# Linear attention and two gated feed-forward layers in one program: r and k turned on VectorE, token blocks of 256 and 512, loops unrolled

### Which function is being tuned?

```python
for t in range(S):                                   # attention, per batch and head
    kt, vt, rt = (k[:, :, t], v[:, :, t], r[:, :, t])
    cur = np.einsum('bhd,bhe->bhde', u[None] * kt, vt)
    y[:, :, t] = np.einsum('bhd,bhde->bhe', rt, state + cur)
    state = w[None, :, :, None] * state + np.einsum('bhd,bhe->bhde', kt, vt)
...
x = attn_out.transpose(0, 2, 1, 3).reshape(B * S, H * D)      # 3072 x 384
xn = x / np.sqrt(np.mean(x * x, axis=-1, keepdims=True) + 1e-06) * rms_g
g = xn @ w_gate                                               # layer 1, 384 -> 1536 -> 384
x = (g * (1.0 / (1.0 + np.exp(-g)))) * (xn @ w_val) @ w_out
x = (1.0 / (1.0 + np.exp(-(x @ w_gate2)))) * (x @ w_val2) @ w_out2   # layer 2, same shapes
```

### What was edited?

r and k are loaded twice: in rows, and as blocks of which VectorE's 32 x 32 transposes make the turned form; the decay is then multiplied onto the turned form (`decay_r` on GpSimd, `decay_k` on GpSimd or VectorE). ScalarE copies the two heads' turned r into a tile that is zero elsewhere (`spread`), and one product of 128 x 128 by 256 columns gives both heads' scores, in place of two products on 64 rows each; one VectorE operation masks both. TensorE's transposes of r and k are gone, as are the warm-up products beside the early units. Layer 1 has blocks of 256, 256 and then five of 512 tokens, layer 2 six of 512. The lead has 11 units; block 0 carries 8 units in its 12 steps, and the five blocks after it up to 16 each, so some steps have two. Four weight slices instead of two are staged for layer 1; every third slice's low part is made by VectorE and the others by GpSimd. All loops are unrolled.

```diff
-TB = 384
-UNIT_LEAD = NF + 3
+SIZES = [2, 2, 4, 4, 4, 4, 4]
+CB2 = 4
+LEAD = 11
+STAGES1 = 4
...
+            def blocks(tile, dst):
+                return dve.transpose(dst.rearrange("p a (i s) -> p a s i", s=SUB),
+                                     tile.rearrange("p a (s d) -> p a s d", s=SUB)[:, :, :, 0:32])
+            def turn_k(c):
+                dve.wait_ge(arr_k_in, 64 * (c + 1))
+                if c >= 2:
+                    dve.wait_ge(attended, PAIRS * (c - 1))
+                blocks(arr_k_of(c), kT[:, c % 2, :, :]).then_inc(k_blocks, 1)
...
+            def decay_r(c):
+                pool.wait_ge(r_blocks, c + 1)
+                pool.wait_ge(r_pow_done, PAIRS)
+                pool.tensor_tensor(rT[:, c % 2, :, :], rT[:, c % 2, :, :], r_pow[:, :, :], ALU.mult).then_inc(rT_done, 1)
...
+            def spread(a):
...
+                act.copy(bd[0:D, s, 0:P], rT[0:D, c % 2, p, :])
+                act.copy(bd[HP:HP + D, s, P:2 * P], rT[HP:HP + D, c % 2, p, :]).then_inc(bd_done, 1)
...
-                for e in range(2):
-                    last = dve.tensor_tensor(scoreT[:, s, e, :], scores_of(i, a, e), mask, ALU.mult)
-                last.then_inc(masked, 1)
+                dve.tensor_tensor(scoreT[:, s, :, :], scores_bank(a)[:, 0:2 * P].rearrange("p (e t) -> p e t", e=2),
+                                  mask.unsqueeze(1).broadcast_to([P, 2, P]), ALU.mult).then_inc(masked, 1)
...
-                for e in range(2):
-                    rows = slice(e * HP, (e + 1) * HP)
-                    last = pe.matmul(scores_of(i, a, e), kr[rows, 0:P], kr[rows, P:2 * P],
-                                     start=True, stop=True, skip_group_check=True)
+                pe.matmul(scores_bank(a)[:, 0:2 * P], kT[:, c % 2, p, :], bd[:, s, :],
+                          start=True, stop=True, skip_group_check=True).then_inc(scores_done, 1)
...
-                if early(i, a):
-                    warm_up(1, increment_of(i, a)[:, 0:2 * D], ident, ident[:, 0:2 * D])
...
+            def weights_lo(f):                      # VectorE; f = 1, 4, 7, 10
+                dve.wait_ge(whi_done, f + 1)
+                dve.tensor_tensor(w_lo[:, f, :], stage1[f % STAGES1], w_hi[:, f, :].bitcast(f32),
+                                  ALU.subtract).then_inc(wlo_dve, 1)
...
+            def step(n):                            # TensorE
+                us = UNITS_OF[n]
+                gate(n)
+                if us:
+                    scores(us[0])
+                value(n)
+                if us:
+                    attend(us[0])
+                    grow(us[0])
+                for c in TURNS_OF[n]:
+                    turn_input(c)
+                if us[1:]:
+                    scores(us[1])
                 if n >= 1:
+                    down(n - 1)
+                if us[1:]:
+                    attend(us[1])
+                    grow(us[1])
```

More of the change, by code:

```diff
@@ L42, with unit_table, turn_table, block_of @@
 GT = 8
-FIRST_HEADS = (slice(0, 2), slice(2, 4), slice(4, H))
-WARM_UP = 10
-WCH = 9 * P
+WCH = 9 * P
+SUB = 4
+FINE = 8
+RUN = SUB * D
+ROWS_A = (3 * D + 32, 3 * D + 16)
+SIZES = [2, 2, 4, 4, 4, 4, 4]
+FIRST = [sum(SIZES[:j]) for j in range(len(SIZES))]
+NB1 = len(SIZES)
+CB2 = 4
+NB2 = NC // CB2
+N1 = NF * NB1
+NSTEP = N1 + NF * NB2
+RING = 8
+BLOCK_OF = [j for j, s in enumerate(SIZES) for _ in range(s)]
+LEAD = 11
+WARM_UP = 10
+STAGES1 = 4
+def unit_table():
+    table = [[] for _ in range(NSTEP)]
+    count = PAIRS * SIZES[1]
+    for k in range(count):
+        table[(2 * k + 1) * NF // (2 * count)].append(LEAD + k)
+    a = LEAD + count
+    for j in range(1, NB1):
+        for k in range(PAIRS * 4):
+            if a < UNITS:
+                table[NF * j + k * NF // (PAIRS * 4)].append(a)
+                a += 1
+    return table
+UNITS_OF = unit_table()
+STEP_OF = {a: n for n, us in enumerate(UNITS_OF) for a in us}
+def turn_table():
+    table = [[] for _ in range(NSTEP)]
+    for c in range(2, NC):
+        n = STEP_OF[PAIRS * c + PAIRS - 1] + 1
+        while len(UNITS_OF[n]) > 1:
+            n += 1
+        table[n].append(c)
+    return table
+TURNS_OF = turn_table()
+def block_of(n):
+    return n // NF if n < N1 else NB1 + (n - N1) // NF
+def width(n):
+    return P * (SIZES[n // NF] if n < N1 else CB2)
+def ring_start(j):
+    return P * (FIRST[j] % RING if j < NB1 else CB2 * ((j - NB1) % 2))
+def on_dve(f):
+    return f % 3 == 1
+def updates_before(a):
+    return (CS - 1) * PAIRS * (a // (CS * PAIRS)) + min(a % (CS * PAIRS), (CS - 1) * PAIRS)
+def carries(a):
+    return 0 < (a // PAIRS) % CS < CS - 1
+def carries_before(a):
+    return (CS - 2) * PAIRS * (a // (CS * PAIRS)) + min(max(a % (CS * PAIRS) - PAIRS, 0), (CS - 2) * PAIRS)
 def fused_attention_ffn(nc, r, k, v, w, u, rms_g, w1, w2, consts, out):
@@ L227, in slices_split_at @@
[L227 to L257, removed]
+        def heads(ap):
+            return ap.rearrange("p (h d) -> p h d", h=H)
@@ new lines, in pair_cols, with is_first, is_final, early @@
+        def pair_cols(pair):
+            return slice(2 * pair * D, 2 * (pair + 1) * D)
+        def is_first(c):
+            return c % CS == 0
+        def is_final(c):
+            return c % CS == CS - 1
+        def early(a):
+            return a < LEAD
+        def scores_bank(a):
+            return up[0] if early(a) and a % 2 else ps_s
+        def increment_of(a):
+            return up[1 + a % 2][:, 0:2 * D] if early(a) else ps_y[:, DM:DM + 2 * D]
+        def output_bank(c):
+            return acc[1 + c % 2] if early(PAIRS * c + PAIRS - 1) else ps_y
@@ new lines, in natural, with load_blocks @@
+        def natural(src, c):
+            return chunk_of(src, c).rearrange("h t d -> t h d")
+        def load_blocks(queue, tile, src, c, loaded):
+            for e in range(2):
+                for q in range(2):
+                    rows = chunk_of(src, c)[e::2, :, :].rearrange("a (i s) d -> i a (s d)", s=SUB)
+                    n = ROWS_A[q]
+                    p0 = 32 * (2 * e + q)
+                    queue.dma_start(tile[p0:p0 + 32, :, 0:n], rows[:, :, 32 * q:32 * q + n]).then_inc(loaded, 16)
@@ L271, in needs_general, with wait_lo1 @@
+        def wait_lo1(engine, f):
+            if on_dve(f):
+                engine.wait_ge(wlo_dve, sum(on_dve(g) for g in range(f + 1)))
+            else:
+                engine.wait_ge(wlo_pool, sum(not on_dve(g) for g in range(f + 1)))
         def needs_general(engine):
@@ L310, in _ @@
-            load_chunk(sp, 0, 3)
[L312 to L315, removed]
-            with sp.Fori(0, B - 2) as i:
-                for c in range(8, 8 + CS):
-                    load_chunk(sp, i, c)
-            for c in range(8 + (B - 2) * CS, NC):
-                load_chunk(sp, 0, c)
-            sp.wait_ge(y_done, NC)
+            blocks_k(0)
@@ new lines, in _ @@
+            rows_v(0)
+            rows_k(0)
+            rows_v(1)
+            rows_k(1)
+            blocks_k(1)
+            sp.dma_start(g_all[:, :], rms_g.partition_broadcast(P)).then_inc(wide_in, 16)
+            weights1(0)
+            weights1(1)
+            blocks_r(1)
+            blocks_k(2)
+            blocks_r(2)
+            weights1(2)
+            weights1(3)
+            rows_v(2)
+            rows_k(2)
+            rows_r(2)
+            weights1(4)
+            weights1(5)
@@ L322, in _ @@
+            blocks_k(3)
+            blocks_r(3)
+            rows_v(3)
+            rows_k(3)
+            weights1(6)
+            weights1(7)
+            rows_r(3)
+            weights1(8)
+            blocks_k(4)
+            rows_v(4)
+            weights1(9)
+            rows_r(4)
+            rows_k(4)
+            blocks_r(4)
+            weights1(10)
+            weights1(11)
+            for c in range(5, NC):
+                chunk(c)
+            sp.wait_ge(attended, UNITS)
             for f in range(NF):
-                load_weights(sp, 1, f)
+                weights2(f)
@@ L324, in _ @@
             sp.wait_ge(xs_turned, NC)
-            sp.dma_start(y[0:1, :], w.rearrange("(a h) d -> a (h d)", a=1)).then_inc(row_in, 16)
-            def store(i, j):
-                sp.wait_ge(acc_read, NB + 2 * i + j + 1)
-                rows = out.rearrange("(n s p) d -> n p s d", s=CB, p=P)[bass.ds(2 * i + j, 1), :, :, :].rearrange("n p s d -> (n p) s d")
-                sp.dma_start(rows, raw[:, j % 2, :].rearrange("p (s n) -> p s n", s=CB)).then_inc(stored[j % 2], 16)
-            with sp.Fori(0, NB // 2 - 1) as i:
-                for j in range(2):
-                    store(i, j)
@@ L344, in _ @@
-            sp.wait_ge(stored[1], 16 * (NB // 2 - 1) + 16 * CB)
+            sp.dma_start(u_all[0:1, :], w.rearrange("(a h) d -> a (h d)", a=1)).then_inc(row_in, 16)
+            for j in range(NB2 - 1):
+                sp.wait_ge(acc_taken, NB1 + j + 1)
+                sp.wait_ge(acc_taken_dve, j + 1)
+                t0 = CB2 * j * P
```

(238 more changed lines are left out.)

1053 lines of the change are left out of this document (482 added, 571 removed).

### What did one profiled run look like?

The page is one execution under the profiler, slowest core; times in us unless marked ns, Lnnn a source line. Parts: engine busy times, 40 slices in busy tenths (PEclk is TensorE's granted clock), DMA queues, the critical chain, the costliest instruction groups (busy, mean ns, idle before and its releaser), DMA issues.

```text
span 1127.9 us, 17409 instructions
## 1 busy us (share of the span) xinstructions
PE 1110.7 (98%) x6604; PEld 1062.5 (94%) x6604; DVE 449.5 (40%) x1017; ACT 307.8 (27%) x651; POOL 227.5 (20%) x226
## 2 busy tenths in 40 slices
PE   8999999999999999999999999999999999999997
PEld 7889899999899998999999999999999999999997
DVE  4655455554555554555543332222222222222221
ACT  2124322222222222222222443222222222222222
POOL 4545622222222222222210462010101010101000
PEclk7579999999999999999999999999999999999999
DMA  7204211111111111111101240000000000000000
GB/s 158 71 22 120 70 22 22 22 22 23 23 23 35 30 22 24 22 22 22 22 1 43 78 129 5 1 22 1 22 1 22 3 19 5 16 9 12 14 8 24
DMA packets 101701, 34.69 MB, mean 31 GB/s; under 512 B 76657, under 2 KB 101618, under 8 KB 101618
## 3 DMA queue, kind: packets, MB, share of 16 engines
q1 hardware_dynamic: 101618, 33.57, 12.0%
HBM read 28.84 MB, written 4.72 MB: 30 GB/s over the span
## 4 chain that ended last, share of the span: by engine, by line
PE 96%; DVE 2%; issue 1%; ACT 0%; DMA 0%; POOL 0%; SPq 0%; DVEq 0%; ACTq 0%
PE up L974 55%; PE acc L1017 26%; PE ps_t L923 3%; PE ps_y L952 3%; PE ps_y L955 1%; PE ps_y L948 1%; PE ps_t L911 1%; PE ps_t L912 1%; PE up L1041 1%; PE acc L952 1%; PE up L955 1%; DVE y L731 1%; PE ps_t L965 1%; PE up L923 0%; DVE x_lo L737 0%
## 5 line engine op out<-in xcount | busy, mean ns | idle before, releaser
L974 PE MATMUL up<-x_hi,w_hi 128*128 128x384 f32 x1152 | 402.9, 350 | 0.7 <-DVE x_lo L737 0.7
L974 PE MATMUL up<-x_lo,w_hi 128*128 128x384 f32 x1152 | 387.4, 336 | 0.0
L974 PE MATMUL up<-x_hi,w_lo 128*128 128x384 f32 x1152 | 387.1, 336 | 0.0
L751 DVE TENSOR_TENSOR hid<-up,hid 128x384 f32<-128x384 f32 x192 | 107.1, 558 | 353.9 <-PE up L974 353.9
L974 PEld LDWEIGHTS up<-x_hi,w_hi 128*128 128x128 f32 x1152 | 216.8, 188 | 11.0 <-DVE x_lo L737 1.1
L974 PEld LDWEIGHTS up<-x_lo,w_hi 128*128 128x128 f32 x1152 | 217.4, 189 | 0.0
L974 PEld LDWEIGHTS up<-x_hi,w_lo 128*128 128x128 f32 x1152 | 217.0, 188 | 0.0
L545 ACT CAST h_hi<-hid 128x384 fp32r<-128x384 f32 x192 | 98.8, 514 | 384.6 <-DVE hid L751 384.6
L539 ACT ACTIVATE hid<-up 128x384 f32<-128x384 f32 x192 | 94.6, 493 | 261.9 <-PE up L974 261.9
L756 DVE TENSOR_TENSOR h_lo<-hid,h_hi 128x384 fp32r<-128x384 f32 x192 | 122.5, 638 | 73.3 <-ACT h_hi L545 71.5
L1017 PE MATMUL acc<-h_hi,w_hi 128*128 128x384 f32 x288 | 103.4, 359 | 0.0
(11 more groups left out here) (141 smaller groups left out, 1269.1 us busy)
## 6 DMA issues: line engine op xcount, KB each, us to landing
raw<-in_r SPq DMA_DIRECT2D x22, 192.0 KB, 2.8
raw<-in_k SPq DMA_DIRECT2D x22, 192.0 KB, 3.4
raw<-in_v SPq DMA_DIRECT2D x22, 192.0 KB, 3.6
out<-raw SPq DMA_DIRECT2D x7, 576.0 KB, 3.0
y<-in_moe_w_gate SPq DMA_DIRECT2D x12, 192.0 KB, 2.7
y<-in_moe_w_val SPq DMA_DIRECT2D x12, 192.0 KB, 3.1
y<-in_moe_w_out SPq DMA_DIRECT2D x12, 192.0 KB, 3.4
raw<-in_moe_w_gate SPq DMA_DIRECT2D x12, 192.0 KB, 2.6
```

The lines of the kernel that those rows point to most:

```text
L751: dve.tensor_tensor(hid[:, n % 2, :], up[(2 * n + 1) % 3][:, 0:TB], hid[:, n % 2, :], ALU.mult).then_inc(hid_done, 1)
L974: last = pe.matmul(out_ap, lhs, rhs, start=(done == 0), stop=(done == total - 1))
```

### How fast was the old version?

| quantity | before |
|---|---|
| timed, 3 runs | median 1111.63 us (1110.02 to 1129.47) |
| span of the profiled execution | 1127.9 us |
| TensorE busy | 1110.7 us, 98% of the span |
| VectorE busy | 449.5 us, 40% |
| ScalarE busy | 307.8 us, 27% |
| GpSimd busy | 227.5 us, 20% |
| moved by DMA | 34.69 MB, 101,701 packets |

### What did the forecast say?

The prediction took the kernel to be bound by TensorE from end to end and summed 1111.6 - 18 + 6 - 10 - 10 + 3 to about 1082 us, range 1060 to 1104.

### Faster or slower?

Run time went up by 2.9%.

| | before | after |
|---|---|---|
| timed median | 1111.97 us (1110.02 to 1129.47, 4 runs) | 1142.40 us (1140.95 to 1144.34, 4 runs) |
| span of the trace | 1127.9 us; a second trace 1110.7 us | 1139.2 us |
| TensorE busy | 1110.7 us, 98% of the span | 1069.9 us, 94% |
| VectorE busy | 449.5 us | 476.6 us |
| moved by DMA | 34.69 MB | 51.06 MB |

The ratio is 1.0291, 95% interval 1.0268 to 1.0314: slower (the two medians of the table alone give 1.0274).

What follows compares the result with a forecast made beforehand.

Steps and rivals of the forecast that it cites:

- The transposes and scores: Layer-1 attention units: 81 units without transposes, 0.22 us of each unit, give -18 us; scores should be neutral.
- the single score pass: Scores in each attention unit: as many columns as the four partial passes, so neutral.
- The four units moved out of the lead: Attention units that leave the lead: they cost 1.56 us each, +6 us.
- The lead: Before layer 1: 11 units instead of 15, no transposes or warm-ups; layer 1 starts at about 46 us; counted -10 us.
- The first blocks: Blocks of 256 tokens: a weight slice needed every 4 us or so, and block transposes on VectorE, +3 us.
- The widths: Block width: if 13 ns is per instruction, 756 fewer instructions (4428 instead of 5184) give -10 us.
- The strongest way to the other side: Lead, first blocks: late VectorE or weights stall TensorE, 0.50 clock returns; 30 to 50 us, about 1130 us; slower 0.09.

### Why was the prediction wrong?

**The main cause.** The prediction added up TensorE's stream, lead and widths, and put nothing on the boundaries between the blocks of layer 2; there lay most of the loss. The changed kernel gives two of a block's four output banks to VectorE to copy out (before, ScalarE copied all three). These copies stood in VectorE's program behind a hidden product that needs the value products under way, so TensorE waited 3.25 us at each of five boundaries, 16.3 us in all, and at four of them the clock then stood at 0.50 for 3.4 or 6.8 us. Layer 2 took 482.0 us instead of 457.7. With those copies moved to the start of the step, and nothing else changed, the kernel took 1117.6 us instead of 1142.4 and layer 2 456.8 us: 24.8 of the 30.4 us lost. The Trainium skill, "TensorE: Matmul & The Clock Gate", section "HAM oscillation — how this bites in real kernels", says that waits between matmuls bring the half-rate clock back and that the products after each wait then run at it; the trace agrees at four of the five boundaries, with products 0.32 us apart behind the wait instead of 0.17, and at the fifth they stayed at 0.17.

The miss of 60 us has three large parts, and one gain that hid some of it. The boundaries, which had no term, cost 24 us; the lead came out 20 us worse than forecast and the first blocks 25; the transposes and scores gave 17 more than forecast. The widths gave 4 less.

**The transposes and scores**, forecast at -18 us for 81 units. Right in kind, too small: in full blocks, with the turning of the layer's inputs counted in, a unit fell from 1.95 to 1.52 us, 0.43 in place of 0.22, some -35 us. The forecast called the single score pass neutral; it took 0.43 us where the four partial products took 0.64.

**The four units moved out of the lead**, forecast at +6 us, 1.56 each: they cost 1.52 each. The number is right by luck: the unit of before was put at 1.78 us and the saving at 0.22, where full blocks show 1.95 and 0.43, and the two errors cancel.

**The lead**, forecast to start layer 1 at 46 us and to give 10. This step failed. It was read from the trace of 1127.9 us, whose lead of 64.8 us ran at the 0.50 clock. A second trace of the same kernel, 1110.7 us long, kept the full clock until 41 us and started layer 1 at 48.1. The changed kernel started it at 58.3: 10 us later, not earlier, with four units fewer. The forecast saw a difference of 16 us between trace and median and guessed at this stretch, yet credited a saving against it. The new lead has other engines in its way: its TensorE was idle 11.3 of the 30 us from 30 to 60 us, where in the longer trace of before it had been idle 0.2. Moving the block loads of r and k ahead of weight slices, with VectorE's copies already at the start of the step, brought the start from 59.0 to 54.1 us and the time from 1117.6 to 1113.3. More filler products at the start and beside the units, with the loads left late, brought the full clock up to 19 us but the start 2.1 us later (61.1) and the time to 1120.1; with the loads moved as well, TensorE had the full clock up to 21 us, yet came to the same products at 22.3 us as with the loads alone, waiting 3.15 us for GpSimd in place of 1.12, and layer 1 started at 56.8 us, later than 54.1. So up to there the clock was not what held it. What holds the rest of the lead is open.

**The first blocks**, forecast at +3 us for weight slices needed every 4 us and VectorE's block transposes. Of the terms that the sum had, this one was off by most. The blocks of 256 tokens took 141.9 us together. Their products alone need 648 x 0.12 = 77.8 us and their 24 units 24 x 1.52 = 36.5, so 27.6 us are waits and low clock: TensorE was idle for 21.7 us from 58 to 200 us, and the clock was at 0.50 until 62.2 us and then for 20.4 us more in three stretches. With GpSimd's split of weight slice 3, in front of which it had sat for 12.9 us, put behind the norm, the longest wait (7.3 us) shrank to 2.7, a later step grew by 4.0 us, and layer 1 was 0.9 us longer. Several engines are late there one after another; which of them would have to be relieved is open.

**The widths**, forecast at -10 us from 13 ns of fixed cost for each instruction. In layer 1 it held: products 0.2265 us apart at 512 columns (73.4 us for 324) and 0.12 at 256 are 13 ns over their columns, as at 384. That is five blocks 1.5 us shorter and two that cost 2.9 us more together, about -5 us. In layer 2 a block took 74.7 us, against 74.9 for as many tokens before, so it gave about 1 us where the same 13 ns promised 5.6; why isn't shown. The total was near -6.

**The strongest way to the other side**, named at 1130 us: TensorE made to wait in the lead and the first blocks, and each wait bringing the 0.50 clock. The waits came, for about +38 us (10 and 28), and the 0.50 clock came back three times in the first blocks; without layer 2's boundaries the steady gain would nearly have paid for it (1117.6 us with the copies moved). The terms as measured, from 1112: +10 lead, -35 units, +6 moved units, -5 width and +28 waits in layer 1, +24 layer 2, about 1140 us, against 1142.4.

### What carries over to other kernels?

When a block's results are shared out between two engines, look where each engine's copy stands in its own program: a copy that stands behind an operation fed by the waiting engine costs the whole chain, and the idle time just ahead of it in the timeline is the sign. Before pricing a stage, check that the trace is of the same length as the timed median; if not, take a second trace, since a saving read from a slow-clock stretch may not exist in the runs that count. Taking work off the bounding engine in a stage whose other engines are nearly as late can give the time to their waits, so after a rewrite sum the idle time of the bounding engine by stage before looking at its operations.

### What did the runs show of the hardware that was not expected?

**The lead's clock in one unchanged program.** Of 25 runs of the kernel before on one chip, five lay at 1111.2 to 1112.3 us, one at 1122 and nineteen at 1127.4 to 1129.9. The two traces differ in the lead: at 0.50 from 12.0 to 70.0 us in the long one, at full clock until 41.2 in the short one. The four runs of the changed kernel, and the six with VectorE's copies moved to the start of the step, each lie within 4 us of one another. What decides it at the start isn't shown. The shorter length is thus the rarer one on this chip: against the median of the 25 runs, 1128.2 us, the changed kernel is 1.3% slower, not 2.9%.

**GpSimd's long operations stop VectorE where both read SBUF.** The kernel after, GpSimd's timeline and then VectorE's:

```profile
104.38 2.61 POOL L561 TENSOR_TENSOR w_lo<-y,w_hi 128x1152 fp32r<-128x1152 f32 x1
```

```profile
72.60 0.62 DVE L885 SCALAR_TENSOR_TENSOR y<-y,stat,g_all 128x384 f32<-128x384 f32 x1 [0.87 <-POOL stat L557]
...
104.44 2.96 DVE L885 SCALAR_TENSOR_TENSOR y<-y,stat,g_all 128x384 f32<-128x384 f32 x1 [0.21 <-POOL stat L557]
```

The same operation takes 0.62 us alone and 2.96 us when it starts 0.06 us behind GpSimd's weight split; it ends at 107.40, some 0.4 us after the split. It is no single case: in seven of the eight traces, the first of the kernel before among them, it starts twice just behind such a split and takes 2.94 to 2.97 us each time. It is on the path to TensorE's `turn_input` both before and after. The Trainium skill, "SBUF — State Buffer", section "SBUF: two separate sides", says that VectorE operations with two SBUF inputs and GpSimd share a pair of ports by an exclusive lock, which the one that starts first holds for its whole instruction; the rows agree. No run took the long splits away, so what this costs in all isn't shown.

**A clock record can have a gap.** In the trace of the kernel with VectorE's copies at the start of the step, the record of granted clocks begins at 48.1 us, and the windows ahead of it say 1.00. Its first score pass is as long as in the kernel after, 1.19 us, where the rate is 0.50; so it ran at the half rate too, and the lengths of the products are the safer reading.
